# Distance two in place of three between h's and x2's products, with rings of three places for g

## The diff under test

The distance is two chunks from the first chunk to the last, where it was two for the first nine and three from then on (one x2 product was left out at chunk 9 to get there). The rings of `g_hi` and `g_lo` have three places in place of four. No instruction is added or taken away.

```diff
-    LAG = 3
-    RAMP = 8
-    GR = 4
+    LAG = 2
+    GR = 3
...
             for c in range(FC * (B + 1)):
                 first_product(c)
-                if c <= RAMP:
-                    if c >= LAG - 1:
-                        second_product(c - LAG + 1)
-                elif c > RAMP + 1:
+                if c >= LAG:
                     second_product(c - LAG)
                 side_work(c)
             for c in range(FC * (B + 1) - LAG, FC * (B + 1)):
```

## The program it belongs to

```python
def _moe_ref(x, w_in, w_out):          # 4608 tokens, 512 wide, 2048 hidden
    h = x @ w_in
    g = h - np.tanh(h)
    return (g @ w_out).astype(np.float32)

def reference(**kwargs):
    attn_out = _attn_ref(**attn_kwargs)      # 8 batches, 8 heads: 512 rows of x, 32 of state
    x = attn_out.transpose(0, 2, 1, 3).reshape(B * S, H * D)
    x = _moe_ref(x=x, **moe_kwargs)          # x2 in the kernel
    return _moe2_ref(x=x, **moe2_kwargs)     # 8 experts, each token goes to one
```

## The kernel as it stood

| what | value |
|---|---|
| time, median of 3 runs | 1172.46 us (1168.92 to 1172.66) |
| the profiled execution's own time | 1172.58 us |
| its span | 1170.7 us |
| TensorE matmul (PE) busy | 1152.4 us, 98% |
| VectorE (DVE) / ScalarE (ACT) / GpSimd (POOL) busy | 61% / 56% / 44% |
| chain that ended last, share of PE | 93% |
| granted TensorE clock | 0.998 |

### Its profile

How to read it: one execution, slowest core, us unless ns; L and a number is a source line. 1 busy time by engine, 2 the same in 40 slices (tenths; PEclk the granted TensorE clock), 3 DMA queues, 4 the chain that set the end, 5 groups by cost and what they waited for, 6 DMA issues and landing times.

```text
span 1170.7 us, 19944 instructions
## 1 busy us (share of the span) xinstructions
PE 1152.4 (98%) x6528; PEld 917.6 (78%) x6529; DVE 710.2 (61%) x952; ACT 649.9 (56%) x1138; POOL 518.2 (44%) x381
## 2 busy tenths in 40 slices
PE   7999999999999999999999999999999999999997
PEld 5777787777777777777778877888888888878886
DVE  5898888888888888888875776000605041391400
ACT  4777676776767767676665643333343333433432
POOL 3552334433443344433433445444545464554544
PEclk9999999999999999999999999999999999999999
DMA  9200301103012030030110435111424242372311
GB/s 349 103 21 2 111 1 42 70 1 111 1 24 88 1 111 1 2 109 1 37 55 11 134 100 198 36 45 45 160 71 137 81 129 87 117 227 69 100 36 43
DMA packets 54400, 89.72 MB, mean 77 GB/s; under 512 B 16832, under 2 KB 34882, under 8 KB 53316
## 3 DMA queue, kind: packets, MB, share of 16 engines
q1 hardware_dynamic: 35140, 68.76, 18.2%
q0 software_dynamic: 7568, 20.03, 5.1%
q10 hardware_dynamic: 11632, 0.15, 0.5%
HBM read 70.21 MB, written 20.02 MB: 77 GB/s over the span
## 4 chain that ended last, share of the span: by engine, by line
PE 93%; DMA 3%; DVE 2%; ACT 1%; issue 1%; POOL 0%; ACTq 0%; SPq 0%; DVEq 0%; POOLq 0%
PE ps L1179 87%; PE ps L1447 3%; PE ps L1251 1%; DMA Araw<-x_rows,take 1%; PE ps L1382 1%; DVE u L1031 1%; DMA take<-expert_tokens 1%; PE ps L1199 1%; DMA xr<-in_x_cols 0%; DVE u L1033 0%; DVE u L1028 0%; DMA out_rows<-sread,put 0%; ACT u L671 0%; ACT u L668 0%; ACT th L710 0%
## 5 line engine op out<-in xcount | busy, mean ns | idle before, releaser
L1179 PE MATMUL ps<-W,A 128*128 (+1 forms) x1872 | 446.9, 394 | 2.3 <-ACT A L716 1.3
L1179 PEld LDWEIGHTS ps<-W,A 128*128 128x128 f32 x1872 | 345.6, 188 | 72.0 <-issue 3.0
L583 POOL TENSOR_TENSOR g_lo<-u,g_hi 128x512 fp32r<-128x512 f32 (+1 forms) x144 | 178.6, 1240 | 382.3 <-PE ps L1179 269.1
L1179 PE MATMUL ps<-g_hi,wout 128*128 128x512 f32 x1024 | 338.5, 391 | 0.0
L1179 PEld LDWEIGHTS ps<-g_hi,wout 128*128 128x128 f32 x1024 | 192.6, 188 | 41.8 <-POOL g_lo L583 0.9
L1031 DVE COPY_PREDICATED u<-big,th 128x512 f32<-128x512 uint8 (+1 forms) x144 | 206.3, 1433 | 21.5 <-DVE u L1028 13.7
L1179 PE MATMUL ps<-A,G 128*128 128x512 f32 x768 | 205.0, 402 | 4.9 <-DVE u L1033 4.9
L1179 PE MATMUL ps<-g_lo,wout 128*128 128x512 f32 x512 | 199.4, 390 | 0.0
L1179 PEld LDWEIGHTS ps<-A,G 128*128 128x128 f32 x768 | 138.8, 189 | 66.0 <-issue 31.0
L1017 DVE CAST W<-xn 128x1024 fp32r<-128x1024 f32 x28 | 21.5, 768 | 268.5 <-PE ps L1179 268.3
L668 ACT ACTIVATE u<-ps 128x512 f32<-128x512 f32 (+1 forms) x144 | 83.1, 577 | 145.7 <-PE ps L1179 115.1
(11 more groups left out here) (180 smaller groups left out, 1164.5 us busy)
## 6 DMA issues: line engine op xcount, KB each, us to landing
xn<-in_w_experts SPq DMA_DIRECT2D x32, 512.0 KB, 3.6
xr<-in_x_cols SPq DMA_DIRECT2D x16, 512.0 KB, 4.1
xn<-in_x_rows SPq DMA_DIRECT2D x8, 1024.0 KB, 7.4
x_rows<-xr SPq DMA_DIRECT2D x32, 256.0 KB, 3.9
sp<-in_w_experts SPq DMA_DIRECT2D x16, 512.0 KB, 3.5
xr<-in_w_experts SPq DMA_DIRECT2D x16, 512.0 KB, 4.2
win<-in_w_in SPq DMA_DIRECT2D x4, 1024.0 KB, 12.5
Araw<-in_w_out SPq DMA_DIRECT2D x6, 512.0 KB, 5.3
```

The source lines that it names most:

```text
L583: nc.gpsimd.tensor_tensor(g_lo[:, c % GR, 0:n], u[:, c % 2, 0:n], g_hi[:, c % GR, 0:n], ALU.subtract).then_inc(g_lo_made, 1)
L1179: return nc.tensor.matmul(o, l, r, start=start, stop=stop)
```

## On the chip

The kernel now needs 4.9% more time.

The change made the kernel slower: 1230.12 us (median of 4 runs, 1227.98 to 1232.95) against 1172.56 us before, a ratio of 1.0494 with a 95% interval of 1.0474 to 1.0515. That is 57.6 us.

A forecast was written before the change was run, and what follows sets the result against it. TensorE was taken to bound the dense part, with 93% of the span. 1172.46 + 10 + 1 − 1 = 1182.5 us, put at 1181.5 for absorbed stalls; 8 times in 10 between 1175.5 and 1188 us.

The forecast's parts named there:

- one chunk of distance for g's low part: Dense part: behind each product for h stands the x2 product of a chunk whose low part was made last.
- late by 0.17 and 0.22 us: Chunks without side work: GpSimd finishes two low parts this long after TensorE began the products that would now read them.
- The stalls would not fade: Dense part: the low part's delay follows TensorE's own step; the strongest opposite case, stalls fading, gave 1171 us.
- the 1 us that the prediction took off: Whole kernel: some stalls are absorbed by the chunk behind them, lowering 1182.5 to 1181.5 us.
- 9 chunks × 0.14 us: Chunks without side work, about 9 of 16: 0.14 us more each, 1.3 us a batch, 10 us over 8 batches.
- The rings of three cost nothing: Rings: a place is asked back as many chunks behind as it is released, before and after, so they add nothing.
- The terms of 1 us each way: Sum: 1 us added near 600 us and at the dense part's end, 1 us subtracted for the lost switch.
- the lost switch from two to three: At the switch of distance: a wait of 1.07 us ahead of a product for h goes, counted as 1 us less.
- the stretch near 600 us and the end: Where VectorE's routing work delays g, and at the dense part's end with one product less as cover: 1 us more.

## Review

### Why the prediction was wrong

The main cause of the loss is a wait that the prediction didn't have. The kernel works on batches of 16 chunks, and the distance says how many chunks TensorE's product for x2 stays behind its product for h. With the distance cut to two, TensorE comes to the four banks that hold the old batch's x2 one chunk earlier, but ScalarE's order still holds the copies out of these banks behind the tanh work of the chunk that TensorE has just made. TensorE stood about 3.3 us at each of eight batch ends, 26.0 us in all, and then mostly ran near half its clock for some microseconds (granted clock 0.53 and 0.62 in the 4 us behind one of the stops). In the batch followed most closely the two together cost 5.1 us, which makes about 41 us of the 57.6 for eight. With only these copies moved one chunk earlier the kernel took 1190.83 us, 39.3 us less; with only these copies moved one chunk later, the kernel before took 1211.14 us, 38.2 us more than the 1172.95 us it was compared with. Most of the rest, 16.2 us, was short waits for g's low part: they went when each x2 product was made to begin with the high part.

Point by point:

- The prediction said that the change takes away one chunk of distance for g's low part (`g_lo`, which GpSimd makes and each x2 product reads), and counted nothing else that this distance covers. That step failed: it put the hand-over of the x2 banks at nothing, and it cost about 41 us. The same distance also separated the last x2 product of a batch from the first of the next, which share four banks, and there the first bank was free only about 1.9 us before TensorE needed it in the kernel before (copies begun at 332.46, first bank free about 0.75 us later, product at 335.12). A chunk at a batch end is 5.34 us long, so taking one away left TensorE 3.4 us short, and the step at the batch end grew from 5.34 to 8.77 us. Both the order of the code and the timeline of before showed it.
- The low part, by the prediction, would be late by 0.17 and 0.22 us. This held to the hundredth: with the x2 products begun by the high part, the low parts ended 0.17 and 0.22 us behind the product's start.
- The stalls would not fade, because ScalarE casts a chunk of g only behind the next chunk's tanh work. This held: the short steps stay at 4.2 to 4.3 us through a whole batch. So the 1 us that the prediction took off for stalls that the next chunk absorbs had no ground.
- Their size, 9 chunks × 0.14 us, 10 us in all, was too small. The nine chunks lost 1.5 us a batch in place of 1.3. Three more, with side work of about 1 us, were counted as covered, but they lost 0.13 to 0.18 us each as well. That makes 2.0 us a batch; taking the wait for the low part behind two matmuls gave back 16.2 us in all. The price per step had been read from a step of 4.22 us; the more common one is 4.29.
- The rings of three cost nothing. This held: with rings of four put back alone the kernel took 1227.39 us, a batch of 82.36 us in both.
- The terms of 1 us each way, for the lost switch from two to three and for the stretch near 600 us and the end, show only as waits, not as times. With the copies one chunk earlier, TensorE waited about 1.2 us more near 600 us than in the kernel before and about 1.2 us more at the end of the dense part. The wait of 1.07 us at the switch was gone, but one of 0.81 us for a low part stood in the first batch. With the wait for the copies and those for the low part both taken away, the kernel at distance two took 1174.63 us, 1.001 of the kernel before (0.9994 to 1.0025), so what is left is at most about 3 us.

The sum from the rows of the kernel after is 41 us at the batch ends and 16 us in the steps between, 57 us of the 57.6; by the two experiments it is 39.3 and 16.2, 55.5 us. The stops themselves could have been read from the kernel before. What the clock adds behind them could not: it differs from stop to stop.

### What to carry to other kernels

A software distance on one engine covers every hand-over between the two pieces of work, not only the buffer that the constant is named after: list all the semaphores that the moved piece waits on, those of a loop's first and last turn too, and read the spare time of each from the timeline. When the distance is changed, the other engines' written orders have to move with it; here four copies moved by one chunk were worth 39 us. A matmul group can begin with the operands that come first, and 0.45 us of such work hid a late operand entirely.

### What the runs showed of the hardware

The same stop of TensorE, 3.26 us long, was followed by very different losses. Three kernels had seven such stops each between full batches: the kernel after, the same with rings of four places, and the kernel before with the copies one chunk later. Behind two of the 21 stops the granted clock stayed at 1.00 and the next step took 0.1 us more than its usual 5.34; behind the other 19 the step took 1.4 to 2.9 us more, with a granted clock of 0.50 to 0.62 in the stretches shown. The short waits for the low part, most of them 0.1 to 0.2 us a step, hardly touched it: with them in place, and the long ones gone, the run's granted clock was 0.998. What such a stop costs beyond itself can so be given only as a mean, here 1.9, 1.6 and 1.4 us in the three kernels.
